# Search pieces one step apart, and the second token turn moved ahead of the last step's second layer

**Profiler page.** How to read it: one execution, slowest core, us unless ns; L and a number is a source line. 1 busy time by engine, 2 the same in 40 slices (tenths; PEclk the granted TensorE clock), 3 DMA queues, 4 the chain that set the end, 5 groups by cost and what they waited for, 6 DMA issues and landing times.

```text
span 1039.0 us, 17048 instructions
## 1 busy us (share of the span) xinstructions
PE 1009.4 (97%) x6145; PEld 903.4 (87%) x6145; DVE 732.7 (71%) x2509; ACT 517.8 (50%) x1052; POOL 158.1 (15%) x146
## 2 busy tenths in 40 slices
PE   8999888899999999999999999999999999999997
PEld 8989844888889888988898889988998899989996
DVE  2899978877787778877887788778967643454321
ACT  1466645435453546354635453545354545453543
POOL 3799902000110001000200010001100110011001
PEclk9999989999999999999999999999999999999999
DMA  9888624510241014201420143013301341033000
GB/s 355 305 283 284 215 84 146 190 38 1 82 147 57 1 65 148 73 1 62 135 89 1 62 122 102 1 62 97 129 1 61 95 153 36 1 111 113 1 1 31
DMA packets 30276, 102.31 MB, mean 98 GB/s; under 512 B 3952, under 2 KB 4080, under 8 KB 30064
## 3 DMA queue, kind: packets, MB, share of 16 engines
q1 hardware_dynamic: 26352, 88.63, 25.6%
q0 software_dynamic: 3840, 12.59, 3.6%
HBM read 88.62 MB, written 12.58 MB: 97 GB/s over the span
## 4 chain that ended last, share of the span: by engine, by line
PE 77%; DVE 11%; ACT 4%; POOL 3%; DMA 3%; issue 2%; SPq 0%; POOLq 0%; DVEq 0%
PE psum L724 23%; PE psum L726 22%; PE psum L725 22%; PE psum L586 3%; PE psum L572 2%; POOL product L1292 2%; DVE hits L1012 1%; DVE tally L1016 1%; PE psum L593 1%; PE psum L602 1%; DVE wb_lo L1207 1%; DVE wa_lo L1204 1%; PE psum L655 1%; DMA rows_io<-x_rows,tok 1%; ACT wa_hi L876 1%
## 5 line engine op out<-in xcount | busy, mean ns | idle before, releaser
L1224 DVE SCALAR_TENSOR_TENSOR soft<-psum,soft 128x384 f32<-128x384 f32 x128 | 71.2, 557 | 129.3 <-ACT soft L905 129.0
L724 PE MATMUL psum<-mT_hi,kept 128*128 128x384 f32 x416 | 145.5, 350 | 0.0
L726 PE MATMUL psum<-mT_hi,kept 128*128 128x384 f32 x416 | 140.0, 337 | 0.0
L725 PE MATMUL psum<-mT_lo,kept 128*128 128x384 f32 x416 | 139.9, 336 | 0.0
L901 ACT ACTIVATE soft<-psum 128x384 f32<-128x384 f32 x128 | 62.9, 492 | 133.2 <-PE psum L726 133.2
L726 PE MATMUL psum<-kept,a_lo 128*128 128x512 f32 x312 | 123.6, 396 | 0.0
L725 PE MATMUL psum<-kept,a_hi 128*128 128x512 f32 x312 | 123.2, 395 | 0.0
L724 PE MATMUL psum<-kept,a_hi 128*128 128x512 f32 x312 | 121.3, 389 | 0.0
L1305 POOL DMA_INDIRECT rows_io<-x_rows,tok x24 | 25.2, 1052 | 584.6 <-DVE tok L1190 579.7
L911 ACT CAST a_hi<-soft 128x384 fp32r<-128x384 f32 x128 | 65.7, 513 | 92.8 <-DVE soft L1224 92.8
L724 PE MATMUL psum<-xT_hi,wa_hi 128*128 128x384 f32 x256 | 89.3, 349 | 1.5 <-DVE xT_lo L1197 1.4
(11 more groups left out here) (159 smaller groups left out, 2273.8 us busy)
## 6 DMA issues: line engine op xcount, KB each, us to landing
w_raw<-w_expert SPq DMA_DIRECT2D x64, 512.0 KB, 3.6
chunk<-qkv SPq DMA_DIRECT2D x48, 512.0 KB, 6.1
w_raw<-w_mlp SPq DMA_DIRECT2D x37, 512.0 KB, 3.5
x_rows<-row SPq DMA_DIRECT2D x24, 256.0 KB, 3.0
gate_cols<-gate_c SPq DMA_DIRECT2D x1, 2048.0 KB, 16.5
qtab<-c_qtab SPq DMA_DIRECT2D x5, 256.0 KB, 9.6
mask<-c_mask SPq DMA_DIRECT2D x1, 512.0 KB, 5.4
rows_io<-x_rows,tok POOLq DMA_INDIRECT x24, 3.6
```

Source lines behind the costliest of these rows:

```text
L724: e.matmul(o, lh, rh, start=start, stop=False, skip_group_check=True)
L725: e.matmul(o, lh, rl, start=False, stop=False, skip_group_check=True)
L726: return e.matmul(o, ll, rh, start=False, stop=stop, skip_group_check=True)
L1224: e.scalar_tensor_tensor(out=q, in0=psum[:, work_bank(("step", s)), 0:CAP], scalar=0.0, in1=q, op0=ALU.max, op1=ALU.add).then_inc(soft_don ...
```

**Old kernel.**

| | before |
|---|---|
| median of 3 runs | 1042.61 us (1040.58 to 1045.31) |
| the profiled execution | 1040.95 us, span 1039.0 us |
| TensorE matmul (PE) busy | 1009.4 us, 97% of the span |
| TensorE weight load (PEld) busy | 903.4 us, 87% |
| VectorE (DVE) busy | 732.7 us, 71% |
| ScalarE (ACT) busy | 517.8 us, 50% |
| chain that ended last | PE 77%, DVE 11%, ACT 4% |

**Task.**

```python
y = retention(q, k, v)                       # 4 batches, 8 heads, 768 tokens, head size 64
x = y.transpose(0, 2, 1, 3).reshape(3072, 512)
logits = x @ w_gate                          # 8 experts, 384 tokens each
for idx in argsort(-logits.flatten()):       # greedy: best logit first
    tok, e = idx // 8, idx % 8
    if assigned[tok] >= 0 or counts[e] >= 384: continue
    assigned[tok] = e; counts[e] += 1
for e in range(8):
    m = assigned == e
    out[m] = maximum(x[m] @ w1[e], 0) @ w2[e]            # 512 -> 1024 -> 512
h = out @ w_in                                           # 512 -> 2048
result = (maximum(h, 0) + log1p(exp(-abs(h)))) @ w_out   # 2048 -> 512
```

**Modification.** In rounds 1 to 5 the eight search pieces of the expert steps stood in quarters 0, 5, 8, 12, 15, 19, 22 and 26 (four to a step); they now stand in 0, 5, 9, 13, 17, 21, 25 and 30. The piece at 30 is in the last expert step, and the low part of that step's activation is now made ahead of it. The second pair of token blocks is turned behind the first layer of the round's last step, ahead of that step's activation and of the second layer that follows, and no longer at the step's end; this holds for the transposes, the high copies and the low parts.

```diff
-    in_expert = [0] + [5 + 7 * n // 2 for n in range(2 * (FE * per_step - 5) // 7)]
+    in_expert = [0] + list(range(5, FE * per_step - per_step, per_step)) + [FE * per_step - 2]
...
             plan.append(("first", s, 1))
+            if more and i == per_round - 1:
+                plan.append(("turn", r + 1, range(KD // 2, KD)))
             plan.append(("act", s))
...
+        if s < total and i == FE - 1:
+            plan.append(("low", s))
         if more and i == listed:
             plan.append(("route", r + 1))
         quarter(2)
...
         if s < total and i == FE - 1:
-            plan.append(("low", s))
             for d in range(KD):
                 plan.append(("expert_last", r, d))
                 plan.append(("keep_mid", r, d))
...
-        if more and i >= per_round - 2:
-            half = i - per_round + 2
-            plan.append(("turn", r + 1, range(half * KD // 2, (half + 1) * KD // 2)))
+        if more and i == per_round - 2:
+            plan.append(("turn", r + 1, range(KD // 2)))
```

**After the run.** Faster: a run takes 0.87% less time than it did.

The changed kernel took 1033.42 us, the median of 6 runs (1030.69 to 1035.57); six runs of the kernel before had a median of 1041.59 us. The ratio on record is 0.9913, 95% interval 0.9884 to 0.9942: faster by 0.6 to 1.2% (the two medians alone give 0.9922). Over 26 runs on one chip the kernel before had a median of 1041.49 us, so the difference of medians is 8.1 us.

A forecast was written before the change was run, and what follows sets the result against it. The prediction took TensorE to bound the rounds. From 1042.6 us it subtracted 3.0 us for handovers and 3.7 us for tallies, giving 1035.9 us; with about 1 us for new holes it forecast 1036.8 us, range 1033.5 to 1041.5.

The forecast's parts named there:

- TensorE bounds the rounds, so only its holes can be won: In one round of 106.10 us TensorE's matmuls are busy for 105.36 us, VectorE 83.55 us; only gaps in TensorE's stream can be won.
- Seven handovers at 0.43 us each, 3.0 us: At each new expert's first layer, turning the second pair earlier closes the wait for its low part, saving 3.0 us overall.
- Each closed hole is won in full: In TensorE's stream, every gap closed should shorten the kernel by that gap's full size.
- Late tallies at 0.75 us a round, 3.7 us: In five rounds, spacing search pieces one per step removes most small-matmul waits for VectorE's tally, an estimated 3.7 us overall.
- The sum of 6.7 us: Over the expert rounds, the handover saving of 3.0 us and the tally saving of 3.7 us were both subtracted.
- About 1 us left for new small holes: Allowance for new small gaps, placed nowhere in particular, between the summed 1035.9 us and the predicted 1036.8 us.
- The base: The whole-kernel time before the change from which the forecast subtracted its savings: 1042.6 us.
- The way to slower: At seven handovers, transposes awaiting their bank and last-step search work delaying low parts make 1 us holes: about 1047 us.

**Why the prediction was right in its mechanism and short in its size.**

The kernel became faster by about 8 us because TensorE's stream of matmuls in the expert rounds lost its two repeated holes: the wait of a new expert's first matmuls for the token low parts (at the handover, where a round starts), and the waits of the small counting matmul for VectorE's tally. A round runs from one expert's first matmul to the next one's. From round 1 to round 7 the trace is 6.93 us shorter, and in a round read in full TensorE has become busy for the whole of the time (104.67 of 104.67 us, before 105.32 of 105.97 us).

- **TensorE bounds the rounds, so only its holes can be won.** Right. Nothing was taken off any engine, and with both holes closed a round came down from 105.97 to 104.67 us. The idle time of 0.65 us in the round before undersells this: the round got shorter by 1.30 us. A matmul of 384 columns is recorded as 0.33 us long while the next one starts 0.17 us behind it, so the first part of every hole is covered by the recorded end of the matmul ahead of it. Only the distance between starts shows the hole's full size: at the handover 0.60 us against 0.17 us, a loss of 0.43 us, where the trace lists a wait of 0.26 us. The Trainium skill (Perfetto Trace Analysis, "Tensor Engine Instruction (MATMUL, LD_WEIGHTS)") says that the end of a matmul is an estimate from its size and a read delay, and calls matmul busy time a poor measure of the distance from the limit ("Identifying the Most-Contended Engine"); the trace agrees, with 97% busy both before and behind a gain of 0.9%.
- **Seven handovers at 0.43 us each, 3.0 us.** Right as a cause; the size came out in part by luck. With the second pair of token blocks turned early its low parts end 1.04 us ahead of the first matmul that waits for them, and the holes are gone, 2.9 us by the distances between starts. They were not alike, though: some 0.53 us in rounds 2 to 5, 0.35 and 0.28 us in rounds 6 and 7, 0.17 us in round 1. The one that was read, 0.43 us, left out 0.1 us at the matmul behind it, and the two errors cancelled.
- **Each closed hole is won in full.** This step failed for the turn alone: a hole can be a shelter for the next one. With only the turn moved the 2.9 us of handover holes closed, but rounds 1 to 7 became 1.75 us shorter (1038.58 us, ratio 0.9977): the holes ahead of the counting matmuls grew from 4.2 to 5.3 us. TensorE then met the late tallies sooner, and its wait at the third counting matmul of a round went from 0.25 us to 0.77 us beyond a free start, because VectorE's tally still came 9.3 us after the round's start, as before. In the two rounds without search pieces in the expert steps the turn gave its 0.32 and 0.36 us in full.
- **Late tallies at 0.75 us a round, 3.7 us.** Right as a cause, too small in size: by the distances between starts they cost 0.83 to 0.86 us a round, 4.2 us in five, and 4.0 us of that is gone. With the search pieces alone moved (and the last low activation ahead of the piece there), rounds 1 to 7 became 3.69 us shorter (1036.86 us, ratio 0.9962); that this is the forecast's figure is luck, since 4.0 us of tally holes closed while the handover hole of round 1 grew by 0.4 us. Search pieces three quarters of a step apart gave TensorE 3.27 us from one counting matmul to the next, and VectorE needed 3.74 us from piece to piece, with the step's weight and activation low parts between. A full step of 4.3 us is enough. Added to the turn the move is worth 5.18 us, as it also frees what the late tallies had held back.
- **The sum of 6.7 us.** Right within 0.3 us: rounds 1 to 7 gave 6.93 us, 2.9 us at the handovers and 4.0 us at the tallies. The two kinds of hole stand one behind the other, so the terms hold for the pair of them and not for either alone.
- **About 1 us left for new small holes.** This was the step that failed in the size of the gain; no row stood behind it. No new hole came: the piece in the last expert step, the later activation of the last step and the earlier use of the accumulator's bank made no wait that the trace lists. The forecast was 5.8 us, and the rounds alone gave 6.93 us.
- **The base and the spread of the runs.** The remaining 2.3 us between 1036.8 us and 1033.42 us are not in the holes. About 1.1 us is the base: three runs gave 1042.61 us, 26 runs gave 1041.49 us. The other 1.1 us may be the granted clock, which differs from run to run: its mean over a run was 0.9902 in the six runs of the change and 0.9888 in the 26 of the kernel before, and a run took 0.8 to 0.9 us more for each 0.001 less in the runs of either kernel (0.0014 more clock, some 1.2 us). At equal clocks of 0.988, 0.989, 0.990 and 0.993 the two kernels stand 7.7, 6.8, 7.6 and 8.9 us apart, from one to eight runs a side, so this is not shown. Whether the change itself had a hand in the clock is open. The lower end of the range, 1033.5 us, had no room for any of this; the median lies 0.08 us below it, much less than the six runs differ among themselves.
- **The way to slower.** The danger that search work in the last expert step delays a low part that TensorE needs is real, and the change avoids it by one move: the low part of that step's activation is made ahead of the search piece. With it put back behind that piece the kernel took 1043.71 us (ratio 1.0018): VectorE was held by the piece for 3.9 us, TensorE waited with 2.07 us between two starts in each of five rounds, and the whole gain was spent. The other half, transposes that wait for the first pair's bank, did not happen.

**What to carry to other kernels.**

Where one engine is full, measure its holes by the distance between starts and not by its idle time, and follow the next wait behind a hole before you price it: closing one alone may only bring the engine sooner to the next late result. Side work on a helper engine belongs at a spacing that is longer than the helper's own time from piece to piece, and behind the results that the full engine needs next. Where side work has a long piece, look first at where that piece falls.

**What the runs showed of the hardware.**

The granted clock fell to half inside the rounds, at places that differ between executions of much the same program. In the kernel before, round 0 lost 2 us to it, and so it did in the changed kernel (0.50 from 199.4 to 201.6 us) and with the turn alone (0.52); with the search alone it did not happen. The first fence has two stretches of that round and the whole round in the kernel before, the second the first of these stretches and the whole round with the search alone (columns as in the round's row above, the granted clock behind POOL):

```profile
190.00:199.00 9.00, 7.11 (x41) 6.64 (x40) 7.75 (x26) 5.11 (x10) 0.00 (x0) 0.95 0.78 260
199.40:201.60 2.20, 2.20 (x9) 2.20 (x8) 2.20 (x5) 0.40 (x1) 0.00 (x0) 0.50 0.00 0
...
187.85:294.72 106.87, 102.92 (x566) 93.13 (x567) 83.45 (x300) 51.28 (x102) 3.15 (x3) 0.98 0.22 73
```

```profile
190.00:199.00 9.00, 7.10 (x42) 6.63 (x42) 8.09 (x27) 5.42 (x11) 0.00 (x0) 1.00 0.82 247
...
187.49:292.39 104.90, 101.22 (x567) 91.62 (x567) 83.18 (x300) 51.02 (x101) 3.15 (x3) 1.00 0.23 73
```

TensorE was idle for 1.9 of the 9 us in which the clock began to fall to 0.50 (1.2 of 2.4 GHz). With the search alone it was idle for the same 1.9 us there, and the clock stayed at 1.00: idle time of this size does not settle it. With the low activation behind the piece, one of the five holes of 2 us was followed by another such stretch, the other four were not:

```profile
547.00:550.00 3.00, 1.27 (x7) 1.12 (x7) 1.79 (x6) 0.29 (x1) 0.00 (x0) 1.00 0.00 0
...
550.50:553.50 3.00, 3.00 (x11) 3.00 (x10) 0.98 (x3) 0.97 (x2) 0.00 (x0) 0.50 0.00 0
553.80:560.00 6.20, 6.20 (x37) 6.04 (x37) 3.15 (x8) 4.28 (x9) 0.00 (x0) 1.00 0.00 0
```

That round took 108.25 us where its neighbours took 106.65 to 106.70 us: a hole of 2 us can cost 3.6 us. The Trainium skill (TensorE: Matmul & The Clock Gate, "What's actually happening") puts the clock down to how busy the array has lately been; both falls here stand behind idle time (1.9 and 1.7 us), which agrees, but idle time as long was also followed by none.
